# Head 2's k and q split ahead of head 1's bits on GpSimd, and the constants behind them

**Profiler page.** One profiled execution on the slowest core, in us unless ns is written; L12 is line 12 of the kernel. 1 busy time (PEld: TensorE's weight loads), 2 busy tenths in 40 slices (PEclk: granted clock), 3 DMA queues, 4 the chain that ended last, 5 costly groups with the idle time before them and its releaser, 6 DMA issues.

```text
span 753.2 us, 19354 instructions
## 1 busy us (share of the span) xinstructions
PE 732.1 (97%) x7785; PEld 633.8 (84%) x7793; DVE 467.8 (62%) x1088; ACT 262.1 (35%) x546; POOL 155.4 (21%) x192
## 2 busy tenths in 40 slices
PE   8899999999998999999999999999999999999996
PEld 5688888888876599999999999888887888788885
DVE  4788888888899989779679523633234333343331
ACT  4777787777852121221222123210122101311011
POOL 4634655565550101101101110000002000100002
PEclk9999999999999999999999999999999999999999
DMA  7275465556430355436336477200001000000001
GB/s 149 54 168 133 115 161 134 136 132 153 122 94 3 116 201 203 141 125 234 129 131 221 154 269 263 74 1 0 1 1 56 0 0 0 28 28 0 0 0 56
DMA packets 59106, 75.07 MB, mean 100 GB/s; under 512 B 28752, under 2 KB 43088, under 8 KB 58160
## 3 DMA queue, kind: packets, MB, share of 16 engines
q1 hardware_dynamic: 56560, 67.15, 30.3%
q0 software_dynamic: 2208, 7.21, 2.9%
q10 hardware_dynamic: 288, 0.01, 0.0%
HBM read 64.92 MB, written 6.29 MB: 95 GB/s over the span
## 4 chain that ended last, share of the span: by engine, by line
PE 91%; DVE 4%; issue 2%; ACT 2%; POOL 1%; DVEq 0%; POOLq 0%; ACTq 0%
PE quad_ps L1549 17%; PE quad_ps L1449 11%; PE quad_ps L1437 11%; PE quad_ps L1265 9%; PE score_ps L1532 8%; PE quad_ps L1532 8%; PE side_ps L1374 3%; PE quad_ps L1206 3%; PE quad_ps L1234 3%; PE score_ps L1248 2%; PE side_ps L1248 2%; PE score_ps L1249 2%; PE side_ps L1249 2%; PE quad_ps L1274 1%; PE quad_ps L1212 1%
## 5 line engine op out<-in xcount | busy, mean ns | idle before, releaser
L1549 PE MATMUL quad_ps<-y_s,w_in_s 128*128 128x512 f32 x576 | 137.9, 390 | 2.7 <-DVE y_s L1155 2.0
L1549 PEld LDWEIGHTS quad_ps<-y_s,w_in_s 128*128 128x128 f32 x576 | 108.0, 188 | 26.1 <-DVE y_s L1155 2.8
L1173 DVE TENSOR_TENSOR gate<-quad_ps,sig 128x512 f32<-128x512 f32 x48 | 33.2, 692 | 145.9 <-ACT sig L653 145.9
L529 ACT ACTIVATE att_area<-att_area 128x768 f32<-128x768 f32 x96 | 90.1, 939 | 47.9 <-DVE att_area L866 47.5
L653 ACT ACTIVATE sig<-quad_ps 128x512 f32<-128x512 f32 x48 | 28.7, 598 | 210.5 <-PE quad_ps L1549 210.5
L1437 PE MATMUL quad_ps<-area,experts_w 128*128 128x192 f32 x512 | 96.1, 335 | 1.9 <-ACT area L613 1.6
L1449 PE MATMUL quad_ps<-area,experts_w 128*128 128x192 f32 x512 | 87.2, 328 | 0.0
L1437 PEld LDWEIGHTS quad_ps<-area,experts_w 128*128 128x128 f32 x512 | 81.8, 190 | 2.7 <-ACT area L613 2.7
L1449 PEld LDWEIGHTS quad_ps<-area,experts_w 128*128 128x128 f32 x512 | 82.9, 190 | 0.0
L1532 PE MATMUL score_ps<-w_out_s,gate_s 128*128 128x512 f32 x288 | 72.6, 390 | 0.0
L1532 PE MATMUL quad_ps<-w_out_s,gate_s 128*128 128x512 f32 x288 | 72.6, 389 | 0.0
(11 more groups left out here) (180 smaller groups left out, 1153.6 us busy)
## 6 DMA issues: line engine op xcount, KB each, us to landing
experts_w<-in_moe_w SPq DMA_DIRECT2D x15, 2048.0 KB, 8.5
att_area<-in_v SPq DMA_DIRECT2D x64, 192.0 KB, 3.7
experts_w<-in_moe_w_in SPq DMA_DIRECT2D x8, 512.0 KB, 5.5
w_out_raw<-in_moe_w_out SPq DMA_DIRECT2D x4, 1024.0 KB, 7.9
experts_w<-in_k SPq DMA_DIRECT2D x16, 192.0 KB, 3.3
experts_w<-in_q SPq DMA_DIRECT2D x16, 192.0 KB, 3.5
k_bits<-k_parts SPq DMA_DIRECT2D x16, 192.0 KB, 3.4
x_rows<-att_area SPq DMA_DIRECT2D x8, 384.0 KB, 2.9
```

The source lines that it names most:

```text
L529: nc.scalar.activation(probs[c % 3], probs[c % 3], ACT.Exp, scale=-1.0, bias=neg_max[:, c:c + 1], accum_out=row_sum[:, c:c + 1]).then_inc( ...
L1173: nc.vector.tensor_tensor(gate[:, :], layer_ps[f % 2][:, 0:GT], sig[:, :], ALU.mult).then_inc(s_mul, 1)
L1549: done = nc.tensor.matmul(layer_ps[f % 2][:, 0:GT], w_in_s[:, a, w_cols], y_s[:, c, b, :], start=(c == 0 and a + b == 0), stop=(c == DC - ...
```

**Old kernel.**

| what | before |
|---|---|
| time, median of 3 runs | 756.09 us (754.25 to 757.13) |
| the profiled execution | 754.96 us, its span 753.2 us |
| TensorE busy | 732.1 us, 97% of the span |
| VectorE, ScalarE, GpSimd busy | 467.8, 262.1, 155.4 us |
| GpSimd, head 1's split | 11.59 to 15.05 us |
| GpSimd, constants | 15.30 to 19.70 us |
| GpSimd, head 1's bits | 19.96 to 23.21 us |
| GpSimd, head 2's split | 23.47 to 26.90 us |
| SyncE issues head 2's k and q loads | 16.49 and 17.13 us |
| k and q load, median from issue to landing | 3.3 and 3.5 us |
| TensorE, fillers ahead of head 1's first score tile | 22.21 to 23.25 us |
| TensorE, head 0's q-bit matmuls | from 10.26 us, behind VectorE's k-bit drains (9.16 to 10.19 us) |

**Reference program.**

```python
q_bits = (einsum('bhsd,dk->bhsk', q, proj) > 0)        # B=2, H=8, S=768, D=64, 6 bits
k_bits = (einsum('bhsd,dk->bhsk', k, proj) > 0)
mask = q_bucket[:, :, :, None] == k_bucket[:, :, None, :]
scores = where(mask, scale * q @ k.T, -1e9)
x = softmax(scores) @ v                                # 16 heads -> 1536 x 512
x = moe(x, w_gate, w1, w2)                             # 8 experts, capacity 192, greedy by logit
h = x @ w_in                                           # 512 -> 2048
out = (h * sigmoid(h)) @ w_out
```

**Modification.** GpSimd splits head 2's k and q right behind head 1's, then finishes head 1's bits, and only then makes the constants. SyncE issues head 2's load behind head 0's first v and ahead of head 1's `cross` and v; head 3's load comes behind those, and pair 0 of the loop no longer issues loads of k and q. VectorE's four drains of head 0's bits count on a semaphore of their own, `s_first_bits`, and VectorE adds all four to `s_work_free` at the end. With that TensorE's q-bit matmuls of head 0 and ScalarE's copy of q wait for four drains instead of six.

```diff
--- before.py
+++ after.py
@@ -247,6 +247,7 @@
         s_cross = [sem(f"k_high_crossed{i}") for i in range(2)]
         s_bit_step = sem("bits_step")
         s_halves = sem("halves_ready")
+        s_first_bits = sem("first_bits_drained")
         s_x_full = sem("x_ready")
         s_x_free = sem("x_drained")
         s_proj = sem("proj_loaded")
@@ -353,7 +354,7 @@
 
         PREP_KINDS = ["k", "k", "q", "q", "k_bits", "k_bits", "q_bits", "q_bits"]
         PREP = len(PREP_KINDS)
-        FIRST_NEEDS = [0, 0, 0, 0, 2, 2, 6, 6]
+        FIRST_NEEDS = [0, 0, 0, 0, 2, 2, 4, 4]
 
 
         def prep_bank(h, i):
@@ -403,18 +404,22 @@
             load_qk(1, 1)
             cross(0, k_drained(0))
             load_v(0, 0)
+            sp.wait_ge(s_bits, 1)
+            load_qk(2, 0)
+            cross(1, k_drained(1))
             load_v(1, 1)
             for r0 in (0, D):
                 sp.dma_start(to_x[r0:r0 + D, :, D:DE], w_gate.rearrange("(h d) e -> d h e", d=D)).then_inc(s_wg, 16)
-            cross(1, k_drained(1))
+            sp.wait_ge(s_bits, 2)
+            load_qk(3, 1)
 
             def pair(g, write):
 
-                for p in range(2):
-                    h = 2 * g + p
-                    sp.wait_ge(s_bits, h + 1)
-                    load_qk(h + 2, p)
                 if write:
+                    for p in range(2):
+                        h = 2 * g + p
+                        sp.wait_ge(s_bits, h + 1)
+                        load_qk(h + 2, p)
                     sp.wait_ge(s_pv, 2 * g)
                     load_v(2 * g + 1, 1)
                 cross(0, k_drained(2 * g + 2))
@@ -537,7 +542,7 @@
 
             for i in range(4):
                 drain_work(0, i, 0)
-            act.wait_ge(s_work_free, 6)
+            act.wait_ge(s_work_free, 4)
             nc.scalar.activation(q_bits[0][0:D, :], q_parts[0][0:D, :].bitcast(f32), ACT.Copy).then_inc(s_bit_step, 1)
             for t in range(2):
                 exp_tile(t, t)
@@ -730,7 +735,7 @@
 
             def finish_first_bits():
 
-                hold(s_work_free, 6)
+                hold(s_first_bits, 2)
                 nc.gpsimd.tensor_scalar(k_bits[0][D:P, :], k_bits[0][D:P, :].bitcast(f32), -BIG, k_shift[D:P, :],
                                         ALU.mult, ALU.add).then_inc(s_bit_step, 1)
                 pool.wait_ge(s_bit_step, 2)
@@ -769,15 +774,15 @@
             split_proj()
             finish_first_bits()
             split_rows(1, 1, 0)
+            split_rows(2, 0, 1)
             hold(s_halves, 5)
+            finish_bits(1, 1, k_drained(1) + 2)
             more_constants()
-
-            finish_bits(1, 1, k_drained(1) + 2)
 
             def pair(g, first, last, beside=None):
                 for p in range(2):
                     h = 2 * g + p
-                    if not last:
+                    if not last and not (first and p == 0):
                         split_rows(h + 2, p, g + 1)
                     if beside is not None and p == 0:
                         split_beside(beside, h)
@@ -830,10 +835,10 @@
                 dve.wait_ge(s_work_full, w + 1)
                 if kind == "k_bits":
                     nc.vector.tensor_scalar(k_bits[0][D:P, cols], bank[D:P, 0:HALF], 0.0, None,
-                                            ALU.is_gt).then_inc(s_work_free, 1)
+                                            ALU.is_gt).then_inc(s_first_bits, 1)
                 else:
                     nc.vector.tensor_scalar(q_bits[0][D:P, cols], bank[D:P, 0:HALF], 0.0, q_shift[D:P, :],
-                                            ALU.is_lt, ALU.add).then_inc(s_work_free, 1)
+                                            ALU.is_lt, ALU.add).then_inc(s_first_bits, 1)
 
             def drain_x(h, p, bank):
 
@@ -934,6 +939,8 @@
             dve.wait_ge(s_const, 2)
             for i in range(4, PREP):
                 first_bits(PREP_KINDS[i], i % 2, i, prep_bank(0, i))
+            dve.wait_ge(s_first_bits, 4)
+            dve.sem_inc(s_work_free, 4)
             max_tile(0, 0)
             max_tile(1, 1)
```

**Effect.** The edit hardly moved the run time (-0.25%).

| | before | after |
|---|---|---|
| time, median (18 runs each) | 754.94 us (754.15 to 757.5) | 753.37 us (751.85 to 755.11) |
| ratio to before, 95% interval | 1 | 0.9975 (0.9965 to 0.9985) |
| span of the profiled execution | 753.2 us | 752.5 us |
| GpSimd starts head 1's split | 11.59 us | 11.45 us |
| TensorE's first product with v | 32.81 us | 30.70 us |

What follows compares the result with a forecast made beforehand. The prediction took TensorE, waiting for GpSimd in the first 30 us, as the limit; of 1.9 us of waits ScalarE's drains let 1.8 us be kept: 756.1 - 1.8 = 754.3 us, range 752.5 to 756.6.

Steps and rivals of the forecast that it cites:

- Which wait ends last at 23 to 27 us: TensorE's waits for GpSimd, 1.7 us for head 2's split in two waits and 0.2 us for head 1's q bits, all go.
- What takes over: ScalarE, busy with a softmax tile until about 24.8 us, drains head 2's q near 26.6 instead of 28.41 us: 1.8 us earlier.
- Head 1's bits behind the split: GpSimd's bits of head 1, bound by ScalarE's last sign bits at 20.81 us, end about 22.1 us, ahead of TensorE.
- The load: Head 2's k and q, issued near 11.4 us with median landings of 3.3 and 3.5 us, are there by about 15.5 us.
- The first head: Head 0's q-bit matmuls, not held for k-bit drains, gain some 0.6 us, lost again at 15 us at head 1's split.
- Carried to the end: From 33 us on TensorE is the limit, and the whole 1.8 us lead is carried to the end.
- The strongest way to the other side: Head 2's load, sharing DMA engines with the first v, lands at 19.5 us; head 1's bits end at 26.3 us: about 757.6 us.

**Why the prediction was right.**

**Main cause.** The time fell by 0.25%, 1.9 us by the ratio of the runs and 1.6 us by the medians (754.94 to 753.37 us), because GpSimd's work for heads 1 and 2 no longer holds TensorE up between 23 and 27 us. Before, GpSimd made 4.4 us of constants while head 1's sign bits were being drained, then finished those bits, then split head 2, and TensorE waited 1.7 us for the split and 0.2 us for the bits. The stretch from GpSimd's first split to TensorE's first product with v fell from 21.22 to 19.25 us, by 1.97 us. Two parts share this about equally: with the constants alone moved back, behind head 1's bits and head 2's split in their old order, the stretch was 20.23 us (0.99 us of the gain); placing head 2's split in the time in which GpSimd would otherwise wait for ScalarE brings the other 0.98 us. The second part pays only together with two other steps. With head 2's split early but the constants still ahead of head 1's bits the kernel took 760.32 us, and with everything changed but head 2's load in its old place 759.61 us, where the kernel before took 754.89 us beside them.

**The number.** 754.3 us was forecast and 753.37 us measured. The prediction took 1.8 us off a median of three runs, 756.09 us; over 18 runs the same kernel has 754.94 us, and that accounts for the 0.9 us between the two. What can be compared is the difference: 1.8 us forecast, 1.6 us by the medians and 1.9 us by the ratio.

**Which wait ends last at 23 to 27 us.** The prediction took TensorE's three waits on GpSimd, 1.9 us, as all there was to win. None of the three is left in the changed kernel, and the stretch is 1.97 us shorter.

**What takes over.** It expected ScalarE, busy with a softmax tile until 24.8 us, to hold the drains of head 2's q at 26.6 us and so keep the gain at 1.8 us. ScalarE does take over, as the chain of the changed kernel shows: tile from 23.62 us, drains from 24.67 us, end at 26.31 us. TensorE's next wait for ScalarE, for head 2's sign bits, grew from 0.40 to 0.88 us. Of the 2.1 us between 28.41 and 26.31 us, 0.14 us is this trace's earlier start (GpSimd's split of head 1 starts at 11.45 instead of 11.59 us), which leaves 1.96 us: 0.16 us more than the sum had.

**Head 1's bits behind the split.** The prediction had them bound by ScalarE's last sign bits and done near 22.1 us. They were done at 22.26 us, and it was GpSimd's own row of operations that set it: the split ended at 18.65 us and the first of the three bit operations started 0.36 us later. It costs nothing, since TensorE's fillers reach to about the same time (its score tile starts at 22.74 us).

**The load.** It was to be there by about 15.5 us. GpSimd found k at 15.20 us after 0.31 us of idle time, and q without a wait.

**The first head.** The prediction wrote off the 0.6 us that head 0 gains from q-bit matmuls that no longer wait for the k-bit drains. The trace shows the 0.6 us turned into a new wait of TensorE for head 1's split at 14.94 us; with this part of the change undone the stretch was 19.25 us again and the kernel took 753.55 us.

**Carried to the end.** The prediction had TensorE without idle time from 33 us on and carried the whole lead to the end. The row that it read this from covers 53.4 to 200 us. Between 225 and 257 us TensorE was busy for only 28.8 of 32 us in the kernel before, so behind the attention this step was argued and not read. The runs' times agree with it (interval 1.1 to 2.6 us), but the two profiled executions don't show it: the lead of 2.1 us at 33 us was 1.8 us from 50 to 225 us, 1.5 us at 236 us and 0.7 us from 357 us on. Two of the places can be seen in the changed kernel's timeline of TensorE:

```profile
229.60 1.56 PE L1272 MATMUL quad_ps<-experts_w,att_area 32*64 32x192 f32 x63 [0.67 <-issue]
...
349.80 0.75 PE L1427 MATMUL score_ps<-ident,area 128*128 128x128 f32 x4 [0.54 <-DMA area<-x_rows,ids_now]
```

The first gap was 0.35 us before, and the wait for a row gather wasn't there. Neither touches anything the change moved. With the constants alone moved, the lead did not fall there but rose by 0.2 us; with head 0's part undone it fell by 1.1 us, 0.9 us of that between 225 and 257 us, where the mean granted clock of TensorE was 0.89 (0.95 in the kernel before, 1.00 in the changed one). So single traces differ by about 1 us behind the attention, and the 0.7 us that is left in these two is about half of what the medians show. That it is chance for the changed kernel too is likely but not shown.

The granted clock says how much a single execution can tell. Of 27 executions of the kernel before, the 14 with a mean granted clock of 0.995 or 0.996 took 753.5 to 754.9 us, and the 13 with 0.991 to 0.994 took 755.4 to 758.7 us. In 7 of the changed kernel's 18 the mean was 0.998 or 0.999, which none of those 27 reached, so a part of the measured gain could come from there. It isn't the main part: with head 0's part undone none of 12 executions was above 0.997, and the ratio was still 0.9969 (0.9956 to 0.9983).

**The strongest way to the other side.** The prediction priced a load that lands at 19.5 us at 757.6 us, 1.5 us slower than before. With the load in its old place it landed at 19.7 us, and the kernel took 759.61 us, ratio 1.0050 (1.0032 to 1.0068), with the first product with v 4.0 us later than before, each trace counted from GpSimd's first split. So the mechanism was right and the price less than half of what was measured. Counted so, the first score tile of head 1 came 4.3 us later, where the prediction had 3.1 us: the load was there 8.9 us behind GpSimd's first split (19.73 less 10.86 us), where the prediction's 19.5 us is 7.9 us behind it. The prediction then let 1.6 us of this come back (3.1 less 1.5). Measured, 0.3 us came back: from that tile to the first product with v the kernel took 9.09 us, against 9.35 us before and 7.96 us in the changed kernel. The 1.1 us between the last two figures is where TensorE came out of a 4.5 us wait at half its clock (1.2 instead of 2.4 GHz), which the prediction had no term for.

**What to carry to other kernels.**

Price work that is taken out of an engine's row by how much earlier the next step can then start, not by its duration: 4.4 us of constants moved out of the way were worth 1.0 us, since their place was filled by waiting for another engine's drains. That waiting is where work that needs nothing from those drains belongs, and here it brought as much again, but only with its load moved ahead too: with the late load the same order was 3.8 us slower than the kernel before (0.0050 x 754.89). When a gain is a few tenths of a per cent, compare traces over the stage that was touched, counted from an event ahead of it, and leave the whole time to many runs.

**What the runs showed of the hardware.**

TensorE's clock made a wrong order dearer than its wait. Where TensorE waited 0.8 and 0.9 us for GpSimd, in the kernel before, the granted clock of the stretch 19.5 to 27 us was 1.00. Where it waited 4.0 and 4.5 us, in the kernel with the constants between and the one with the late load, the clock of the stretch 27 to 33.5 us was 0.74 and 0.66, and the first matmul of 128x512 after the wait took 0.77 and 0.76 us where it takes 0.58 us in the changed kernel. From the first score tile of head 1 to the first product with v these two kernels took 0.8 and 1.1 us longer than the changed kernel (8.80 and 9.09 us, 7.96 us). In the kernel with the late load the granted clock was 0.50 from 25 to 27 us, inside the wait, and 1.00 again from 32 us, with TensorE at work since 27.02 us. The Trainium skill, "TensorE: Matmul & The Clock Gate", Part 1, says that the throttled clock is the default and that activity releases it; this trace agrees, as the clock fell in a wait and rose behind it.

GpSimd takes twice as long for an operation with two inputs as for a copy of the same size: 1.00 us for the subtraction of 128x384 fp32 elements and 0.51 us for the copy. The Trainium skill, "GPSIMD Engine Reference", section 2.1 Instruction dispatch, puts this down to one physical read port that both inputs share. The durations agree with that; the port itself is in no trace.
